# Attention and two feed-forward layers on one core: the x halves, the evacuation of pO, the last slot's row sums and the first instructions in another order

### Which function is being tuned?

```python
def _attn_ref(q, k, v):                       # (4, 8, 576, 64) each
    q_d, k_d, v_d = (mean of every 4 rows of q, k, v)      # 144 rows
    out_d = softmax(q_d @ k_d.T / 8) @ v_d
    out_up = np.repeat(out_d, 4, axis=2)
    mask = np.abs(pos[:, None] - pos[None, :]) < 4
    out_local = softmax(np.where(mask, q @ k.T / 8, -1e9)) @ v
    return out_up + out_local

x = attention.transpose(0, 2, 1, 3).reshape(2304, 512)
h = x @ w_in;   g = h * (1.0 / (1.0 + np.exp(-h)));      y = g @ w_out       # 512 -> 2048 -> 512
h = y @ w2_in;  r = np.maximum(h, 0.0); g = s * (r * r) + b; out = g @ w2_out
```

### Which lines change?

Six edits. (1) In tile zero ("tile one" in the change's own words: the first tile of the layer, t = 0) ScalarE evacuates o_down of unit u in slot u, between the last tanh and the last g_high of the slot, not at the head of slot u+1. (2) The high part of an x pair, once a copy on VectorE, is a copy on ScalarE, and VectorE's low part comes later in the slot, behind the maxima. (3) From tile three on, GpSimd's sums of v (v_sums) in the last slot of a tile stand behind that slot's g_low instructions, not ahead of them. (4) GpSimd's very first v_sums wait until VectorE has written the first d_f. (5) SyncE waits for the four clearing memsets of qk_f before it issues the first load of v. (6) The warming products of the first softmax are 11, not 16.

```diff
--- before.py
+++ after.py
@@ -111,7 +111,7 @@
 
 
 
-WARM_START, WARM_COPIES, WARM_FIRST_SOFTMAX, WARM_SOFTMAX = 14, 3, 16, 3
+WARM_START, WARM_COPIES, WARM_FIRST_SOFTMAX, WARM_SOFTMAX = 14, 3, 11, 3
 
 
 SUMS_ORDER = [("v", 0), ("qk", 1), ("v", 1), ("fill", 0), ("qk", 2), ("fill", 1), ("v", 2), ("fill", 2), ("qk", 3),
@@ -391,7 +391,7 @@
 
         def v_pairs(t, u):
             now = tuple(v for v in units(t, u) if v % 2 == 0)
-            return V_PAIRS_IN.get((t, u), (now, (), ()) if u == H - 1 else ((), now, ()))
+            return V_PAIRS_IN.get((t, u), ((), (), now) if u == H - 1 else ((), now, ()))
 
         def weigh_in(t, u):
             return WEIGH_IN.get(t, WEIGH).get(u, ((), (), ()))
@@ -547,6 +547,7 @@
 
                 first = (0, 0, 0)
                 load_qk(unit(first, 0))
+                sp.wait_ge(q_cleared, 4)
                 load_v(unit(first, 0), keys=False)
                 load_qk(unit(first, 2))
                 load_v(unit(first, 0), sums=False)
@@ -1014,32 +1015,36 @@
 
                         sc.activation(y_sb[:, m, :], pY[:, m, 0:T1], ACT.Copy, scale=0.5).then_inc(L[0].y_evac, 1)
 
-                def slot(h, u, t, fill=False):
-
-                    if w := unit(h, u - 1):
-                        evacuate(w)
-                    if u == 1:
-                        tanh1(t, CARRIED)
-                        g_high(L[0], t, CARRIED, 2, T1)
-                    if fill and u:
-                        fill_both(0, 2 * u - 1 + FILLED_AHEAD)
-                    if u == 0 and not (isinstance(t, int) and t == 0):
-                        y_out1(t - 1)
+                def x_pair_high(w):
+
+                    n, half, par, batch, u = w
+                    sc.wait_ge(x_summed, n + 1)
+                    copy(x1[:, par, 0, u // 2, :], x_f[:]).then_inc(x_hi, 1)
+
+                def slot(h, u):
                     ups = UPS[u]
                     together = len(ups) if u == 0 else 1
+                    if u == 1:
+                        tanh1(0, CARRIED)
+                        g_high(L[0], 0, CARRIED, 2, T1)
+                    if u:
+                        fill_both(0, 2 * u - 1 + FILLED_AHEAD)
                     for f in ups[:together]:
-                        tanh1(t, f)
-                    if fill and 2 * u + FILLED_AHEAD < NF:
+                        tanh1(0, f)
+                    if u and u % 2 == 0:
+                        x_pair_high(unit(h, u - 1))
+                    if 2 * u + FILLED_AHEAD < NF:
                         fill_in(0, 2 * u + FILLED_AHEAD)
                     for f in ups[:together]:
-                        g_high(L[0], t, f, 2, T1)
-                    if fill and 2 * u + FILLED_AHEAD < NF:
+                        g_high(L[0], 0, f, 2, T1)
+                    if 2 * u + FILLED_AHEAD < NF:
                         fill_out(0, 2 * u + FILLED_AHEAD)
-                    if w := unit(h, u + 1):
-                        exps(w)
+                    exps(unit(h, u + 1))
                     for f in ups[together:]:
-                        tanh1(t, f)
-                        g_high(L[0], t, f, 2, T1)
+                        tanh1(0, f)
+                    evacuate(unit(h, u))
+                    for f in ups[together:]:
+                        g_high(L[0], 0, f, 2, T1)
 
                 def first_slot(u):
 
@@ -1135,8 +1140,8 @@
 
                 def tile0(h):
                     for u in range(H):
-                        slot(h, u, 0, True)
-                    evacuate(unit(h, H - 1))
+                        slot(h, u)
+                    x_pair_high(unit(h, H - 1))
 
                 def x2_high(t, chunks, T=T2):
                     sc.wait_ge(x2_loaded, 16 * t + 16)
@@ -1264,11 +1269,12 @@
                                      o.outs[0:D, 0:HALF].rearrange("p (a r) -> p a r", r=POOL),
                                      o.o_down[0:D, :].unsqueeze(2).to_broadcast([D, DQ, POOL]),
                                      ALU.add).then_inc(x_summed, 1)
-                    if u % 2:
-                        ve.wait_ge(x_summed, n + 1)
-                        ve.tensor_copy(x1[:, par, 0, c, :], x_f[:]).then_inc(x_hi, 1)
-                        ve.wait_ge(x_hi, half * C + c + 1 - C)
-                        split_lo(ve, x1[:, par, 1, c, :], x_f[:], x1[:, par, 0, c, :], x1_ready)
+
+                def x_pair_low(w):
+                    n, half, par, batch, u = w
+                    c = u // 2
+                    ve.wait_ge(x_hi, half * C + c + 1 - C)
+                    split_lo(ve, x1[:, par, 1, c, :], x_f[:], x1[:, par, 0, c, :], x1_ready)
 
                 def gate1(t, f):
 
@@ -1291,27 +1297,25 @@
                     split_lo(ve, w_in[:, 1, :, f * P:(f + 1) * P], stage_in[:, n % WSLOTS],
                              w_in[:, 0, :, f * P:(f + 1) * P], win_ready)
 
-                def slot(h, u, t, fill=False):
-                    if w := unit(h, u - 1):
-                        evacuate(w)
-                    if u == 1:
-                        gate1(t, CARRIED)
-                    if fill and u:
-                        fill_both(0, 2 * u - 1 + FILLED_AHEAD)
-                    if w := unit(h, u):
-                        pT_copy(w)
+                def slot(h, u):
                     ups = UPS[u]
                     together = len(ups) if u == 0 else 1
+                    if u:
+                        evacuate(unit(h, u - 1))
+                    if u == 1:
+                        gate1(0, CARRIED)
+                    if u:
+                        fill_both(0, 2 * u - 1 + FILLED_AHEAD)
+                    pT_copy(unit(h, u))
                     for f in ups[:together]:
-                        gate1(t, f)
-                    if w := unit(h, u + 1):
-                        maxima(w)
-                    if fill:
-                        fill_both(0, 2 * u + FILLED_AHEAD)
-                    if w := unit(h, u + 1):
-                        normalise(w)
+                        gate1(0, f)
+                    maxima(unit(h, u + 1))
+                    if u and u % 2 == 0:
+                        x_pair_low(unit(h, u - 1))
+                    fill_both(0, 2 * u + FILLED_AHEAD)
+                    normalise(unit(h, u + 1))
                     for f in ups[together:]:
-                        gate1(t, f)
+                        gate1(0, f)
 
                 def first_slot(u):
 
@@ -1453,10 +1457,11 @@
 
                 def tile0(h):
                     for u in range(H):
-                        slot(h, u, 0, True)
+                        slot(h, u)
                         if u == H // 2:
                             set_edges()
                     evacuate(unit(h, H - 1))
+                    x_pair_low(unit(h, H - 1))
 
 
                 ve.memset(x1[:, 1, 0, 0, :].bitcast(F32), 0.0).then_inc(zeroed, 1)
@@ -1571,6 +1576,8 @@
                     buf, m = slots(n, half, u)
                     gp.wait_ge(vd_loaded, 32 * m + 32)
                     gp.wait_ge(vd_summed, m)
+                    if n == 0:
+                        gp.wait_ge(qkd_summed, 1)
                     src = vd_f[:].rearrange("p h c r d -> p (h c) r d")
                     tot = vd_s[:, buf].rearrange("p c h d -> p h c d")
                     gp.tensor_tensor(src[:, :, 0:2, :], src[:, :, 0:2, :], src[:, :, 2:4, :], ALU.add).then_inc(vpair_summed, 1)
```

### What did one profiled run look like?

The page is one execution under the profiler, slowest core; times in us unless marked ns, Lnnn a source line. Parts: engine busy times, 40 slices in busy tenths (PEclk is TensorE's granted clock), DMA queues, the critical chain, the costliest instruction groups (busy, mean ns, idle before and its releaser), DMA issues.

```text
span 930.6 us, 15634 instructions
## 1 busy us (share of the span) xinstructions
PE 920.2 (99%) x5969; PEld 847.5 (91%) x5969; DVE 440.2 (47%) x909; ACT 372.9 (40%) x999; POOL 460.1 (49%) x444
## 2 busy tenths in 40 slices
PE   8999999999999999999999999999999999999998
PEld 8998999999999999999999988888888888888897
DVE  5578536667476475674655642232224223322232
ACT  5665444544534435445345532232223223322322
POOL 7677568779687687784652222222222222222222
PEclk9999999999999999999999999999999999999999
DMA  6655353442523433324017420020002000100100
GB/s 168 198 153 174 94 145 83 107 124 56 123 74 82 117 82 90 109 50 97 1 42 222 148 93 1 1 91 1 0 1 90 0 0 0 68 0 0 41 6 23
DMA packets 87170, 68.75 MB, mean 74 GB/s; under 512 B 38720, under 2 KB 73024, under 8 KB 87104
## 3 DMA queue, kind: packets, MB, share of 16 engines
q1 hardware_dynamic: 86944, 67.71, 26.4%
q10 hardware_dynamic: 160, 0.15, 0.1%
HBM read 52.76 MB, written 15.08 MB: 73 GB/s over the span
## 4 chain that ended last, share of the span: by engine, by line
PE 85%; POOL 5%; DVE 3%; issue 2%; ACT 2%; DMA 1%; SPq 1%; ACTq 0%; POOLq 0%; DVEq 0%
PE pH L897 21%; PE pY L912 21%; PE pY L833 16%; PE pH L828 16%; PE pS L644 3%; POOL weighted L1622 2%; POOL g_hl L337 1%; PE pS L647 1%; PE pH L795 1%; PE pO L714 1%; POOL vd_f L1576 1%; PE pY L856 1%; PE pO L670 1%; POOL vd_sum L1580 1%; DVE act L1276 0%
## 5 line engine op out<-in xcount | busy, mean ns | idle before, releaser
L337 POOL TENSOR_TENSOR g_hl<-act,g_hl 128x288 fp32r<-128x288 f32 (+2 forms) x208 | 199.3, 958 | 439.1 <-ACT g_hl L938 438.7
L833 PE MATMUL pY<-g_hl,w_out_hl 128*128 128x288 f32 x1536 | 236.6, 298 | 1.5 <-POOL g_hl L337 1.5
L833 PEld LDWEIGHTS pY<-g_hl,w_out_hl 128*128 128x128 f32 x1536 | 211.6, 188 | 3.5 <-POOL g_hl L337 2.5
L828 PE MATMUL pH<-x_hl,w_in_hl 128*128 128x288 f32 x1428 | 212.2, 296 | 0.0
L897 PE MATMUL pH<-x_hl,w_in_hl 128*128 128x512 f32 (+1 forms) x960 | 208.7, 368 | 0.0
L912 PE MATMUL pY<-w_out_hl,g_hl 128*128 128x512 f32 x864 | 207.8, 390 | 0.0
L897 PEld LDWEIGHTS pH<-x_hl,w_in_hl 128*128 128x128 f32 x960 | 169.0, 188 | 30.9
L828 PEld LDWEIGHTS pH<-x_hl,w_in_hl 128*128 128x128 f32 x1428 | 196.1, 188 | 0.2 <-DVE act L1276 0.2
L912 PEld LDWEIGHTS pY<-w_out_hl,g_hl 128*128 128x128 f32 x864 | 161.3, 188 | 33.0 <-POOL g_hl L337 0.3
L1509 DVE TENSOR_TENSOR act<-act 128x512 f32<-128x512 f32 (+1 forms) x80 | 55.5, 693 | 269.9 <-ACT act L1183 269.9
L938 ACT ACTIVATE g_hl<-act 128x288 fp32r<-128x288 f32 (+2 forms) x208 | 103.8, 500 | 192.3 <-DVE act L1511 103.9
(11 more groups left out here) (147 smaller groups left out, 778.3 us busy)
## 6 DMA issues: line engine op xcount, KB each, us to landing
qk_f<-qk SPq DMA_DIRECT2D x32, 292.0 KB, 3.2
vd_f<-vp SPq DMA_DIRECT2D x64, 144.0 KB
stage_in<-w_in SPq DMA_DIRECT2D x32, 256.0 KB, 3.1
stage_out<-w_out SPq DMA_DIRECT2D x32, 256.0 KB, 3.1
v_loc<-vp SPq DMA_DIRECT2D x24, 240.0 KB, 4.8
score_bands<-act SPq DMA_DIRECT2D x48, 114.8 KB, 2.6
x_scratch<-y_sb SPq DMA_DIRECT2D x8, 576.0 KB, 3.2
out<-o_sb SPq DMA_DIRECT2D x18, 256.0 KB, 2.1
```

The source lines that it names most:

```text
L337: eng.tensor_tensor(lo, full, hi.bitcast(F32), ALU.subtract).then_inc(signal, 1)
L828: last = pe.matmul(pH[:, f % 2, 0:T1], w_in[:, wp, c, f * P:(f + 1) * P], x1[:, par, mp, c, :], start=c + n == 0, stop=c == C - 1 and n == 2)
L833: last = pe.matmul(pY[:, c, 0:T1], w_out[:, wp, f, c * P:(c + 1) * P], g_hl[:, f % RING, mp, 0:T1], start=f + n == 0, stop=f == NF - 1 and ...
```

### How long did it take before?

| | |
|---|---|
| time before, median of 3 runs | 934.35 us (934.07 to 935.02) |
| the profiled execution's own time | 932.44 us |
| its span | 930.6 us |
| PE busy | 920.2 us (99%) |
| PEld busy | 847.5 us (91%) |
| DVE busy | 440.2 us (47%) |
| ACT busy | 372.9 us (40%) |
| POOL busy | 460.1 us (49%) |
| DVE in 60 to 80 us / 80 to 100 us | 17.17 us / 16.84 us |
| PE in 60 to 80 us / 80 to 100 us | 19.07 us / 18.58 us |
| granted TensorE clock, 0 to 10 / 10 to 15 / 15 to 140 us | 0.92 / 0.83 / 1.00 |

### What was expected?

TensorE was taken to set the time, idle for only 10.4 us. Gains of 1.3 + 1.9 + 1.0 = 4.2 us, less 0.3 us for later v loads, gave 3.9 us: 930.4 us predicted, range 928.8 to 932.6 us.

### Did it help?

New time over old: 0.9926, so faster.

The kernel with the change takes 927.61 us (median of 6 runs, 927.30 to 928.94), beside 934.99 us before (934.07 to 936.27): 7.4 us less by the medians. The ratio worked out over the runs is 0.9926, 95% interval 0.9915 to 0.9938, which is 6.9 us less (5.8 to 7.9). The forecast was 930.4 us with 928.8 to 932.6 us as its range.

A forecast was written before the change was run, and what follows sets the result against it.

The forecast's parts named there:

- 1.3 us for the start: Start: first scores end 0.7 us sooner with GpSimd held back, plus about 0.6 us from dropping five warming products.
- 1.9 us for tile zero: Tile zero: some 1.9 us of TensorE's 2.4 us of waits for x_f come back.
- 1.0 us for the last slots: Last slots, three tiles from the third on: about 1.0 us of the 1.5 us of waits for g_low returns.
- 0.3 us for the later loads of v: Startup: v loads issued about 1.6 us later behind the memsets hold GpSimd's sums for unit two, costing 0.3 us.
- 0.5 us for waits that might take the place of the old ones: Tile zero: the rest of the 2.4 us, beyond 1.9 us, may stay as waits for staged weights or the softmax.
- VectorE's copy of the high x part: Tile zero: a 3.43 us copy just ahead of the x_f waits; moved to ScalarE, about half idle.
- holding GpSimd back during d_f: Start: VectorE's first d_f falls from 1.49 us to about 0.7 to 0.8 us, so first scores end 0.7 us sooner.
- five fewer warming products: Start: TensorE turns to the first softmax sooner, taking away most of the gap behind 16 products, about 0.6 us.
- a lower clock only as a risk of the change: Startup: waits keep TensorE's clock low longer, GpSimd's splits collide in tile zero; about 935.5 us; slower given 0.06.

### Why the forecast had the direction and the places right, the size wrong, and at the start the cause

The main cause of the gain: TensorE, which was busy for 99% of the span, no longer had to stand still or run at half speed in three places. In the two traces these three are worth 2.46 us at the start, 2.70 us in tile zero and 2.05 us in the last slots of tiles three to five, 7.2 us in all, of which 0.2 us in the startup, 0.4 us in tiles one and two and 1.85 us in the last tile of the layer were given back. Each part alone, run against the kernel before, gave 1.5 us (ratio 0.9984, start), 2.1 us (0.9977, tile zero) and 2.4 us (0.9974, last slots). The product of the three is 0.9935, 6.1 us, within the interval of the whole, 0.9915 to 0.9938: the parts add up, and no hidden interplay is needed.

The step of the forecast that failed is its sum, 1.3 us for the start, 1.9 us for tile zero and 1.0 us for the last slots, less 0.3 us for the later loads of v. Each of the three gains was too small: the traces have 2.46, 2.70 and 2.05 us. At the start the reason was wrong too, since the edit that was booked as the cost of 0.3 us gives the gain by itself, and the slow stretch of TensorE in the kernel before stood in the sum at nothing.

**Last slots: right mechanism, half the size.** The forecast took 1.0 us, from three waits of TensorE for g_low (the low part of g, which GpSimd writes) of 0.41 us each in the row of TensorE's products. With the sums of v moved behind g_low and nothing else changed, tiles three to five took 182.77 us instead of 184.85 us, 0.69 us per tile. The row of the weight loads for the same three waits read 0.64 us. A product is booked as busy until its modelled end, 0.30 us (the mean of the line), while products follow each other every 0.13 us (12 in 1.58 us of the chain), so the idle time of the products is short by about the difference at each wait: 0.17 of the 0.23 us between the two rows.

**Tile zero: the waits right, their cause in part, 1.9 us forecast, 2.7 us there.** The same row again: the products' wait for x_f (the finished x, which frees the bank pO) read 2.4 us in two places, that of the weight loads at the same two 2.8 us. The forecast also held back 0.5 us for waits that might take the place of the old ones. None did: with the new order of tile zero alone the tile took 65.40 us, with the whole change 65.39 us, with the old order 68.0 to 68.3 us. The forecast put the two waits down to VectorE's copy of the high x part, which took 3.43 us "just ahead". For the longer wait, of 1.42 us at 87.43 us, the rows bear that out, though the copy is 8 us away: VectorE had no gap from the copy at 75.70 us to 82.7 us, ScalarE waited 3.21 us for the next gate, and all that followed came late, up to x_f at 86.84 us. (The last 0.5 us in front of that x_f is VectorE's own, for the memsets of the edges; ScalarE's o_down was done at 86.35 us.) In the trace of before the copy began under one instruction of GpSimd and lasted across three more:

```profile
74.54 1.29 POOL L337 TENSOR_TENSOR w_out_hl<-stage_out,w_out_hl 128x512 fp32r<-128x512 f32 x1
75.70 3.42 DVE L1269 CAST x_hl<-x_f 128x288 fp32r<-128x288 f32 x1
75.79 0.80 POOL L337 TENSOR_TENSOR g_hl<-act,g_hl 128x288 fp32r<-128x288 f32 x1
76.56 1.28 POOL L337 TENSOR_TENSOR w_out_hl<-stage_out,w_out_hl 128x512 fp32r<-128x512 f32 x1
77.80 1.15 POOL L1561 TENSOR_TENSOR pair<-qk_f 128x580 f32<-128x580 f32 x1
```

For the other wait, of 0.93 us at 68.63 us, the copy was not what took long. It had taken 0.72 us at 58.51 us, and the low part (1.44 us) and a split of w_in (1.64 us) behind it made up most of VectorE's delay; and x_f came last behind o_down, which ScalarE did only after g_high (before; start, us, engine, line):

```profile
67.44 0.44 ACT L938 ACTIVATE g_hl<-act 128x288 fp32r<-128x288 f32 x1 [1.28 <-DVE act L1276]
67.79 0.21 ACT L938 ACTIVATE o_down<-pO 64x72 f32<-64x72 f32 x1
68.03 0.45 DVE L1263 TENSOR_TENSOR x_f<-pO,o_down 64x288 f32<-64x288 f32 x1 [0.62 <-ACT o_down L938]
68.63 0.43 PE L666 MATMUL pO<-ident,prob 96*102 96x96 f32 x3 [0.93 <-DVE x_f L1263]
```

The change moves the x pair and o_down alike, and no run has one without the other, so how the 2.7 us divide between them is not shown.

The four copies of the kernel before took 0.72, 3.42, 0.73 and 0.31 us. The shortest, at 110.69 us, met the last 0.1 us of one instruction of GpSimd, and the next began 0.17 us after it. After the change ScalarE does it in 0.44 us at each of its four places. The Trainium skill, "SBUF — State Buffer", section "SBUF: two separate sides", says that VectorE, for some of its instructions, and GpSimd share one pair of ports, that whichever starts first holds it for its whole instruction while the other is blocked, and that ScalarE takes no part in that. The trace agrees for the copy (3.42 us across GpSimd's instructions, 0.31 us almost clear of them, 0.44 us on ScalarE), and shows one copy that lasted across a row of GpSimd's instructions, not only one.

**The start: the place right, the cause half wrong, 1.3 us forecast, 2.46 us in the traces.** The forecast put 0.7 us down to holding GpSimd back during d_f and 0.6 us to five fewer warming products. In the changed kernel neither is needed. With 16 products instead of 11 beside the other start edits the kernel took 931.95 us instead of 931.96 us (933.47 us before): the first transpose waits for the softmax either way (0.69 or 1.34 us). GpSimd held back alone gave 0.9990 (0.9978 to 1.0001), which is 0.9 us and near the forecast for it but not clear of nothing, with the first transpose at 11.64 us. SyncE's wait for the memsets alone gave the first transpose at 10.04 us and 0.9982, which is all that the start edits give. It acts in three ways: with the first v issued later the keys land sooner, and VectorE starts 0.71 us earlier (4.53 us instead of 5.24 us; 4.38 to 4.53 us in four traces with the wait, 5.24 to 5.67 us in four without); v lands behind d_f, so d_f takes 0.46 us instead of 1.49 us; and TensorE is at full speed from 6 us on. The forecast had counted this edit as a cost of 0.3 us. That cost is real but the smaller side. In the three traces with SyncE's wait and the old tile zero GpSimd's sums for a later unit held TensorE 0.3 to 0.8 us, and the startup behind the first transpose took 31.59 to 32.16 us, where the four traces without the wait have 31.07 to 31.11 us and the trace after has 31.24 us.

**TensorE's speed.** The forecast had a lower clock only as a risk of the change; it was a cost of the kernel before. In its trace the granted clock fell to 0.50 from about 8.3 to about 11.7 us, after TensorE had stood for 0.41 us waiting for the keys and for 1.33 us waiting for d_f, with 7 products between:

```profile
8.00:9.00 1.00, 1.00 (x9) 1.00 (x8) 0.81 (x3) 0.00 (x0) 1.00 (x2) 0.65 0.33 99
9.00:10.00 1.00, 1.00 (x6) 1.00 (x6) 0.54 (x3) 0.92 (x5) 0.89 (x2) 0.50 0.50 166
10.00:11.00 1.00, 1.00 (x6) 1.00 (x6) 0.73 (x5) 1.00 (x7) 0.00 (x0) 0.50 1.00 264
```

(A row is one stretch: its length, busy us of PE, PEld, DVE, ACT and POOL, the granted clock, DMA share, GB/s.) That is 1.2 GHz instead of 2.4 GHz, and 16 warming products took 3.56 us. In the two kernels with SyncE's wait and 16 such products they took 2.36 and 2.37 us. In all four traces with the wait the durations of equal products show no half speed behind 6 us; up to there, in three of the four, six products with qk_f took 0.85 to 1.13 us, against 0.69 us behind it. With GpSimd held back alone the half speed lasted to about 9.4 us (0.69 us for the second two products with d_f, then 2.58 us for the 16).

**What the profile of before could not give.** Its traced execution took 932.44 us, and the six runs beside it had a median of 934.99 us, 2.55 us above; after the change trace and median agree (927.66 and 927.61 us). Part of that is the draw of those six: run again beside the experiments, the kernel before had medians of 933.47 us (29 runs) and 933.79 us (23 runs). From these the changed kernel, which was not run again beside them, is 5.9 and 6.2 us away, about the 6.1 us to which the parts add up. The forecast subtracted terms read from one execution from a median of others, and the old start varies: in two further traces of it, with tile zero or the last slots changed, TensorE's first transpose came at 13.46 and 13.57 us instead of 12.49 us, and the 16 products took 3.73 and 3.82 us. At 179 us the second of these, whose code up to there is that of before, was 1.8 us behind the trace of before: 1.1 us from the start, 0.2 us in tile zero, 0.5 us in tile one. That is most of the 2.55 us, and more than the 1.0 to 1.4 us by the later medians. That the timed runs lost their time at these places is not shown: they left no traces.

**What came back.** The last tile of the layer took 55.47 us instead of 53.62 us. ScalarE there waited for staged weights that SyncE had issued just ahead of a store (after the change; start, us, engine, line):

```profile
481.18 2.65 SPq L467 DMA_DIRECT2D stage_in<-w_in  x2
483.87 0.93 SPq L483 DMA_DIRECT2D x_scratch<-y_sb  x1
484.84 0.73 SPq L474 DMA_DIRECT2D stage_out<-w_out  x1
488.38 0.63 ACT L939 ACTIVATE w_in_hl<-stage_in 128x512 fp32r<-128x512 f32 x1 [4.11 <-DMA stage_in<-w_in]
```

Before, the wait at this place was 1.30 us, and TensorE did not have to wait. It needs neither the new tile zero nor the new last slots: it was as long with only GpSimd held back at the start (4.51 us, tile of 55.80 us). Over the eight traces wait and tile go together: 1.30 and 1.82 us with 53.62 us, 2.40 to 2.44 us with 53.84 to 53.93 us, 2.75 us with 54.28 us, 4.11 us with 55.47 us and 4.51 us with 55.80 us. Why the same load, ahead of the same store, lands 3 us later in one execution than in another stays open, and whether the change makes it likelier is not shown. Open too is how much of the start's 1.9 us at 42 us reaches the end when the start is changed alone: in the traced execution of that kernel it was lost again, by waits for prob_d in tile one (1.5 us, behind slow stores of the score bands) and 0.7 us in the last tile; over twelve runs 1.5 us of it stayed.

### What carries over to other kernels?

Size a wait of TensorE by the idle time of its weight loads, not of its products: here 0.64 us against 0.41 us, and the tile became 0.69 us shorter; in tile zero 2.8 us against 2.4 us, and the tile became 2.7 us shorter. When the first operand that everything waits for is on the queue, hold back the loads behind it until it is well under way: one wait on SyncE gave by itself (0.9982) what it gave together with the semaphore on GpSimd (0.9981), and fewer filler products added nothing. And when the trace is some 2 us off the median of the timed runs, as here (932.44 us beside 934.35 us), the difference belongs in the forecast's range, since a change that removes waits and slow stretches may also remove what varies.

### What was not expected of the hardware?

- TensorE ran at half speed in stretches in which the column of the granted clock reads 1.00: with the old start and tile zero alone changed, two products with d_f took 0.75 us instead of 0.47 us and 16 warming products 3.73 us instead of 2.37 us. The first 14 warming products of every kernel are such a case too (3.64 to 3.73 us, 0.27 us each, against 0.15 us at full speed). The Trainium skill, "TensorE: Matmul & The Clock Gate", section "Seeing it yourself", warns that the trace's clock events have been seen to be unreliable on trn2; these durations agree. Ask the durations of equal products, not the column alone.
- A pause of TensorE of 1.35 us in front of the first softmax did not cost it its speed in the kernel with the change (the two products with d_f behind the pause took 0.41 us, as at full speed elsewhere), while in the kernel before pauses of 0.41 and 1.33 us, with 7 products in the 2.6 us ahead of 7.58 us, were followed by the half speed.
- An instruction of VectorE with two operands in SBUF is drawn out by GpSimd as well as a copy: d_f took 1.49, 1.48 and 1.42 us when GpSimd had begun its sum of v 0.1 to 0.2 us ahead of it, and 0.46 us in each of the five traces in which it had not.
